# Two buffers for the rows and places of the filter, two slots for its input to stage D, and stage D over steps 1 to 12 of the loop instead of 2 to 13

## The diff under test

`rows` and `idx` get a second buffer each, chosen by the batch's parity; the copy of D(b) now waits for the writes of batch b-2, not b-1. POOL waits for the writes of a batch before it issues those of the next. Room is made by `scaled` with one buffer instead of two, `t_place` in the memory of `val`, and `c_in` with two slots instead of three. Stage D, its copies, transposes and logits come one step earlier, so the loop of PE has one step less. The loads of `c_in` come in another order among those of `b_in`: the last chunk of D is now issued behind the third chunk of the next batch's `b_in`. The loop over batches 2 to 4 on PE is unrolled.

```diff
@@ -327,7 +327,7 @@
     NS_C = 3
     NC = G // 4
     NS_A = 4
-    NS_D = 3
+    NS_D = 2
     U_CHUNKS = [(0, 4), (4, 12), (12, 20), (20, U)]
 
     WITH_A = 2
@@ -367,11 +367,11 @@
         a_out = a_all[0:PA]
         b_all = sb("b_in", [128, U, D])
         b_in = b_all[0:PB]
-        scaled = sb("scaled", [2 * HALF, 2, 2, 2, D])
+        scaled = sb("scaled", [2 * HALF, 2, 2, D])
         filtered = sb("filtered", [2 * HALF, 2, 2, D])
         c_in = sb("c_in", [PA, NS_D, 4 * D])
         c_out = sb("c_out", [PB, NS_C, 2, D])
-        rows = sb("rows", [PA, G, ROW])[:]
+        rows2 = sb("rows", [PA, 2, G, ROW])[:]
 
         end_rows = filters[0:PA, 0:G * ROW].rearrange("p (g r) -> p g r", r=ROW)
         row_t = sb("row_t", [128, 4, 4 * PA])
@@ -381,10 +381,23 @@
         mx, best, total = sb("mx", [PA, G]), sb("best", [PA, G]), sb("total", [PA, G])
         slot = sb("slot", [PA, G])
         shifted, val = sb("shifted", [PA, G, E]), sb("val", [PA, G, E])
+        t_place = val
         onehot, exps = sb("onehot", [PA, G, E]), sb("exps", [PA, G, E])
         scan = [sb(f"scan{i}", [128, G, E])[:] for i in range(2)]
-        t_place = sb("t_place", [PA, G, E])
-        idx, end_idx = sb("idx", [PA, G], I32), sb("end_idx", [PA, G], I32)
+        idx2, end_idx = sb("idx", [PA, 2, G], I32)[:], sb("end_idx", [PA, G], I32)
+
+        def rows_of(b, last=False):
+
+            if isinstance(b, int):
+                return end_rows if last or b == B - 1 else rows2[:, b % 2]
+            return rows2[:, bass.ds(b & 1, 1)].rearrange("p o g r -> p (o g) r")
+
+        def idx_of(t):
+
+            if isinstance(t, int):
+                return idx2[:, t % 2]
+            return idx2[:, bass.ds(t & 1, 1)].rearrange("p o g -> p (o g)")
+
         table_buf = table_buffers(nc, ctx, 0)
         halves = lambda x: x.rearrange("p (c f) -> p c f", c=2)
         in_stage = [halves(k["stage"][:, WALL + i * F:WALL + (i + 1) * F]) for i in range(2)]
@@ -506,14 +519,17 @@
                     rows_stored(b)
                     load_b(b, 0)
                 if d is not None:
+                    load_d(d, 2)
                     load_d(d, 3)
-                    load_d(d, 4)
                 if b is not None:
                     load_b(b, 1)
                 if d is not None:
+                    load_d(d, 4)
+                if b is not None:
+                    load_b(b, 2)
+                if d is not None:
                     load_d(d, 5)
                 if b is not None:
-                    load_b(b, 2)
                     load_b(b, 3)
 
             def beside_a(a, d):
@@ -570,20 +586,29 @@
                 load_d(B - 2, c)
             beside_bcd(None, B - 2)
             back_stored(B - 1)
-            for c in range(NC):
+            for c in range(NC - 1):
                 load_d(B - 1, c)
-            for i in range(6, 2 * E):
+            for i in range(6, 2 * PER):
+                load_turned(i)
+            load_d(B - 1, NC - 1)
+            for i in range(2 * PER, 2 * E):
                 load_turned(i)
 
         def gpsimd(pool):
             nc.gpsimd.memset(k["ones"][:], 1.0).then_inc(set_up, 1)
             nc.gpsimd.memset(k["zero_rows"][:], 0.0).then_inc(set_up, 1)
-            nc.gpsimd.memset(rows[:, :, D:], 0.0).then_inc(set_up, 1)
+            nc.gpsimd.memset(rows2[:, :, :, D:], 0.0).then_inc(set_up, 1)
             pool.wait_ge(set_up, 3)
 
             nc.gpsimd.memset(k["zero_rows"][:, TOKEN:TOKEN + 1], BIG).then_inc(set_up, 1)
             nc.gpsimd.memset(wg2[:], 0.0).then_inc(set_up, 1)
             nc.gpsimd.memset(wg[:], 0.0).then_inc(set_up, 1)
+
+            def landed(t):
+
+                for c in range(NC):
+                    pool.wait_ge(scattered[c], 16 * 4 * t)
+                    pool.sem_inc(passed, 1)
 
             def scatter(t, source, places, lo=0, hi=G):
                 pool.wait_ge(placed, t + 1)
@@ -607,8 +632,13 @@
                 for n in range(NB):
                     at = E * CAP + 128 * n
                     pool.dma_start(r[at:at + 128], k["zero_rows"][:]).then_inc(zeros_stored, 16)
-            with pool.Fori(0, B - 1) as b:
-                scatter(b, rows, idx)
+            scatter(0, rows2[:, 0], idx2[:, 0])
+            with pool.Fori(1, B - 1, 2) as b:
+                landed(b)
+                scatter(b, rows2[:, 1], idx2[:, 1])
+                landed(b + 1)
+                scatter(b + 1, rows2[:, 0], idx2[:, 0])
+            landed(B - 1)
             for t, lo, hi in HALVES:
                 scatter(t, end_rows, end_idx, lo, hi)
             for i in range(NC):
@@ -659,11 +689,11 @@
 
             def beside_bcd(b, d):
 
-                for i in range(1, UP + 3):
-                    if d is not None and 0 <= i - 3 < GP:
-                        copy_t(d, i - 3)
-                    if d is not None and i >= 5 and i % 2 == 1:
-                        copy_flat(d, (i - 5) // 2)
+                for i in range(1, UP + 2):
+                    if d is not None and 0 <= i - 2 < GP:
+                        copy_t(d, i - 2)
+                    if d is not None and i >= 4 and i % 2 == 0:
+                        copy_flat(d, (i - 4) // 2)
                     if d is None and i == A_AT:
                         beside_a(1, None)
                     if i <= UP:
@@ -732,35 +762,36 @@
                         dve.wait_ge(tables_in[i], 16 * 4)
                         dve.wait_ge(fi_signed, i + 1)
                 dve.wait_ge(b_done, UP * b + up + 1)
+                if past(b, 1) or up >= 1:
+                    dve.wait_ge(b_filtered, UP * b + up)
                 parts = p_b[up % 2][:].rearrange("p (c d) -> p c d", c=2)
                 both = lambda x: x.broadcast_to([2 * HALF, 2, D])
-                nc.vector.tensor_tensor(scaled[:, up % 2, 0], parts, fr[:, 0:2] if up == 0 else both(fr[:, up + 1:up + 2]),
+                nc.vector.tensor_tensor(scaled[:, 0], parts, fr[:, 0:2] if up == 0 else both(fr[:, up + 1:up + 2]),
                                         ALU.mult)
-                nc.vector.tensor_tensor(scaled[:, up % 2, 1], parts, both(fi[:, up:up + 1]),
+                nc.vector.tensor_tensor(scaled[:, 1], parts, both(fi[:, up:up + 1]),
                                         ALU.mult).then_inc(b_scaled, 1)
                 dve.wait_ge(b_scaled, UP * b + up + 1)
                 if past(b, 1) or up >= 2:
                     dve.wait_ge(c_done, UP * b + up - 1)
-                nc.vector.tensor_tensor(filtered[:, up % 2, 0], scaled[:, up % 2, 0, 0], scaled[:, up % 2, 1, 1],
+                nc.vector.tensor_tensor(filtered[:, up % 2, 0], scaled[:, 0, 0], scaled[:, 1, 1],
                                         ALU.subtract)
-                nc.vector.tensor_tensor(filtered[:, up % 2, 1], scaled[:, up % 2, 0, 1], scaled[:, up % 2, 1, 0],
+                nc.vector.tensor_tensor(filtered[:, up % 2, 1], scaled[:, 0, 1], scaled[:, 1, 0],
                                         ALU.add).then_inc(b_filtered, 1)
 
             def copy_d(b, gp):
                 dve.wait_ge(d_done, GP * b + gp + 1)
-                to = end_rows if isinstance(b, int) and b == B - 1 else rows
-                if to is rows and gp % 2 == 0 and past(b, 1):
-                    dve.wait_ge(scattered[gp // 2], 16 * 4 * b)
+                to = rows_of(b)
+                if gp % 2 == 0 and past(b, 2) and not (isinstance(b, int) and b == B - 1):
+                    dve.wait_ge(scattered[gp // 2], 16 * 4 * (b - 1))
                 nc.vector.tensor_copy(to[:, 2 * gp:2 * gp + 2, 0:D],
                                       p_d[:].rearrange("p (g d) -> p g d", g=2)).then_inc(d_copied, 1)
 
             def beside_bcd(b, d):
 
-                for i in range(UP + 1):
-                    if i < UP:
-                        filter_b(b, i)
-                    if d is not None and 0 <= i - 2 < GP:
-                        copy_d(d, i - 2)
+                for i in range(UP):
+                    filter_b(b, i)
+                    if d is not None and 0 <= i - 1 < GP:
+                        copy_d(d, i - 1)
 
             def logits_of(lo):
                 return p_l if lo == 0 else p_l_end
@@ -784,7 +815,7 @@
 
             def weigh_rows(t, lo=0, hi=G):
 
-                to = rows if hi - lo == G else end_rows
+                to = rows_of(t, hi - lo < G)
                 link = Chain(dve, gate_step, CHAIN_A * t, t + 1, SHIFT + CHOOSE)
                 link(nc.vector.tensor_copy(to[:, lo:hi, TOKEN:TOKEN + 1], tok[:, lo:hi].unsqueeze(2)))
                 link(nc.vector.tensor_scalar(tok[:, lo:hi], tok[:, lo:hi], float(N), None, ALU.add))
@@ -808,7 +839,7 @@
                 link = Chain(dve, place_step, place_base(t), t + 1, 1 + 2 * sum_rounds(hi - lo) + 3)
                 take_place(link, nc.vector, [x[:, 0:hi - lo] for x in scan], t_place[:, lo:hi], slot[:, lo:hi],
                            onehot[:, lo:hi], k["base"][0], hi - lo)
```

(18 more changed lines are left out.)

## What the kernel has to compute

```python
X = np.fft.rfft(x, axis=1)                      # x: 8 x 2496 x 256
y = np.fft.irfft(X * (filt_r + 1j * filt_i), n=2496, axis=1)
x = y.reshape(19968, 256)
# first mixture of experts: E = 8, F = 1024
logits = x @ w_gate;  e = argmax(logits)
gate = softmax(logits)[e]
x = gate * (relu(x @ w1[e]) @ w2[e])
# second one, of its own weights, for the rows with x @ w_skip > 0 alone
x = x + gate2 * (relu(x @ w12[e2]) @ w22[e2])
```

## Where the time went without the edit

| what | before |
|---|---|
| median of 3 runs | 2192.46 us (2188.82 to 2194.68) |
| the profiled execution | 2195.37 us, span 2193.6 us |
| PE busy | 1972.6 us (90%) |
| DVE busy | 1198.4 us (55%) |
| ACT, POOL busy | 631.7 us, 619.9 us |
| PE's share of the chain that ended last | 81% |

### Its profile

How to read it: one execution, slowest core, us unless ns; L and a number is a source line. 1 busy time by engine, 2 the same in 40 slices (tenths; PEclk the granted TensorE clock), 3 DMA queues, 4 the chain that set the end, 5 groups by cost and what they waited for, 6 DMA issues and landing times.

```text
span 2193.6 us, 44036 instructions
## 1 busy us (share of the span) xinstructions
PE 1972.6 (90%) x12561; PEld 1562.2 (71%) x12562; DVE 1198.4 (55%) x3121; ACT 631.7 (29%) x1126; POOL 619.9 (28%) x635
## 2 busy tenths in 40 slices
PE   5789899898865999999899999999997599999996
PEld 2344444444434999999799989999896488889885
DVE  2255556566643565565656565555655455553543
ACT  1323332332212232322323232232321233342422
POOL 1103224423361223332422332332333112121212
PEclk7878999998977999999999999999999799999998
DMA  8867667768452121221212121221112232232311
GB/s 252 268 198 226 202 191 236 245 178 254 127 178 82 50 72 54 72 68 48 78 58 76 42 82 53 68 66 57 39 40 90 67 104 92 85 123 67 100 30 49
DMA packets 160817, 245.14 MB, mean 112 GB/s; under 512 B 21499, under 2 KB 122096, under 8 KB 160767
## 3 DMA queue, kind: packets, MB, share of 16 engines
q1 hardware_dynamic: 105163, 157.90, 23.9%
q0 software_dynamic: 29760, 50.81, 7.1%
q10 hardware_dynamic: 25844, 35.79, 5.3%
HBM read 144.25 MB, written 126.64 MB: 123 GB/s over the span
## 4 chain that ended last, share of the span: by engine, by line
PE 81%; DMA 6%; DVE 5%; issue 5%; POOL 1%; ACT 1%; DVEq 1%; POOLq 0%; SPq 0%; ACTq 0%
PE mix_p_o L1612 30%; PE mix_p_h L1594 15%; PE mix_p_t L1594 15%; PE p_c L895 4%; PE p_d L905 4%; PE p_b L881 4%; PE mix_p_t L1583 3%; DMA a_dram<-a_out 2%; PE p_c L867 2%; PE p_t L917 1%; DMA region<-rows,idx 1%; PE p_l L931 1%; DMA c_dram<-c_out 1%; POOL region L594 1%; DVE scan L230 0%
## 5 line engine op out<-in xcount | busy, mean ns | idle before, releaser
L1612 PE MATMUL mix_p_o<-mix_w_hi,mix_h_hi 128*128 128x266 f32 (+1 forms) x1855 | 534.6, 288 | 17.6 <-DVE mix_rows L1544 7.8
L1612 PE MATMUL mix_p_o<-mix_w_hi,mix_h_lo 128*128 128x266 f32 (+1 forms) x1832 | 520.9, 284 | 0.0
L1612 PE MATMUL mix_p_o<-mix_w_lo,mix_h_hi 128*128 128x266 f32 (+1 forms) x1832 | 520.5, 284 | 0.0
L1349 POOL DMA_INDIRECT out<-mix_rows,mix_out_idx x252 | 249.3, 989 | 442.3 <-DVE mix_rows L1546 345.4
L1612 PEld LDWEIGHTS mix_p_o<-mix_w_hi,mix_h_hi 128*128 128x128 f32 x1855 | 349.5, 188 | 22.7 <-DVE mix_rows L1544 8.4
L1345 POOL DMA_INDIRECT region<-mix_rows,mix_next_idx x168 | 163.9, 975 | 653.1 <-DVE mix_rows L1544 608.5
L1612 PEld LDWEIGHTS mix_p_o<-mix_w_hi,mix_h_lo 128*128 128x128 f32 x1832 | 344.5, 188 | 2.5
L1612 PEld LDWEIGHTS mix_p_o<-mix_w_lo,mix_h_hi 128*128 128x128 f32 x1832 | 345.7, 189 | 0.0
L1405 ACT ACTIVATE mix_h_hi<-mix_p_h 128x512 fp32r<-128x512 f32 x252 | 150.5, 598 | 577.6 <-PE mix_p_h L1594 575.8
L594 POOL DMA_INDIRECT region<-rows,idx x168 | 170.8, 1017 | 384.6 <-issue 384.6
L1506 DVE SCALAR_TENSOR_TENSOR mix_h_lo<-mix_p_h,mix_h_hi 128x512 fp32r<-128x512 f32 x252 | 173.0, 689 | 80.4 <-ACT mix_h_hi L1405 74.3
(11 more groups left out here) (207 smaller groups left out, 2639.7 us busy)
## 6 DMA issues: line engine op xcount, KB each, us to landing
mix_xin<-region SPq DMA_DIRECT2D x65, 520.0 KB, 3.8
stage<-w SPq DMA_DIRECT2D x32, 1024.0 KB, 5.3
a_dram<-a_out SPq DMA_DIRECT2D x48, 416.0 KB
c_dram<-c_out ACTq DMA_DIRECT2D x104, 192.0 KB
c_in<-c_dram SPq DMA_DIRECT2D x48, 416.0 KB
stage<-x_t ACTq DMA_DIRECT2D x36, 416.0 KB
b_in<-a_dram SPq DMA_DIRECT2D x16, 768.0 KB, 5.8
region<-zero_rows SPq DMA_DIRECT2D x16, 520.0 KB, 3.3
```

The lines of the kernel that those rows point to most:

```text
L1349: pool.indirect_dma_start(out=out, out_offset=bass.IndirectOffsetOnAxis(ap=out_idx[:, par, n:n + 1], axis=0), in_=rows[:, par, n, Y:Y + D] ...
L1612: mm = nc.tensor.matmul(p_o[n % 2][:, 0:DX], h[:, f, tok], w[:, f], start=(f == 0 and i == 0), stop=(f == chunks - 1 and i == len(products ...
```

## Forecast, written ahead of the run

PE was taken to set the pace in the filter, with the two mixtures behind it untouched. 2192.5 - 12 (write waits) - 11 (tail) + 6 (late chunk) = 2175.5, so 2176 us, range 2162 to 2191.

## On the chip

About level: a run takes 0.28% more time than it did.

The change made the kernel slightly slower: 2203.3 us (median of 20 runs, 2194.59 to 2208.67) against 2196.48 us for the kernel before in the same number of runs (2188.82 to 2204.81). The ratio is 1.0028, with a 95% interval of 1.0018 to 1.0039.

What follows compares the result with a forecast made beforehand.

Steps and rivals of the forecast that it cites:

- The gain of the second buffer: Copy out of stage D in the filter: no longer waits for the previous batch's indirect writes, 12 us off.
- The gain of the shorter tail: Between last C matmuls and next stage A: transposes fall beside last C, 1.6 us in each of seven passes, 11 us off.
- The cost of the late chunk: Last chunk of c_in, issued behind a b_in load: PE waits some 1 us in each of six passes, 6 us back.
- The way to the other side: Late c_in chunk shares DMA engines, lands 5 us late each pass, drops PE's clock: 2203 us; slower had chance 0.06.

## Looking back

### Why the prediction was wrong

The prediction was 2176 us, in a range of 2162 to 2191, with a chance of 0.82 for faster and 0.06 for slower by over 0.3%. The kernel took 2203.3 us, 1.0028 of the time before. The sum started from 2192.5 us, the median of three runs of the kernel before; over twenty runs it is 2196.5 us, but this 4 us is not what made the forecast wrong.

**The main cause of the outcome is one load that stands behind a wait it does not need.** Stage D's input `c_in` comes in six chunks, and each serves two groups of D's matmuls. With two slots instead of three, the third one, chunk 2, can no longer be loaded while PE runs stage A. In SP's order it came behind the wait for stage A's stores to land and behind a load of `b_in`. In one pass (stage A of one batch, then B and C of another beside D) it went out at 350.20 us, though its slot was free at about 340 us. PE stood idle for it 6.39, 7.13, 7.63 and 5.34 us in four passes, and behind the gap of 7.63 us the granted clock was 0.50 (1.2 GHz), where a pair of D matmuls took 2.03 us and not 1.11. With this one load issued ahead of that wait, and all else of the change as it was, the kernel took 2178.0 us (0.9923 of before): from 0.28% slower to 0.77% faster.

**The gain of the second buffer: the mechanism was right.** The prediction took 12 us off for DVE's copy to `rows`, which waited for the indirect writes of the batch before. In the profile after, that wait is 0 where it was 15.3 us. With chunk 2 issued ahead of the stores' wait, the last chunk ahead of the third load of `b_in`, and stage D on its old steps, so that the buffers are the main difference from the kernel before, it took 2177.9 us beside 2197.4 (0.9926), some 16 us. So 12 us was, if anything, too little. The sum had no term for the clock: behind the wait for the writes it was 0.66 (346 to 351 us of the kernel before). But it had been 0.50 from 338 to 342 us, ahead of most of that wait, so how much of the low clock is due to the wait is not shown.

**The gain of the shorter tail: over-sized.** The tail is the time of PE between the last C matmuls of a pass and the next stage A. The prediction took off 1.6 us in each of seven passes, 11 us. The timeline of the kernel after:

```profile
392.17 1.11 PE L926 MATMUL p_c<-filtered,mc 64*96 64x256 f32 x8 [0.15 <-ACT c_out L673]
...
394.94 0.37 PE L970 MATMUL p_l<-ident,flat 128*104 128x32 f32 x2 [1.05 <-ACT flat L688]
395.14 5.31 PE L898 MATMUL p_c<-stage,ma 104*104 104x512 f32 x11
```

That is 395.14 - (392.17 + 1.11) = 1.86 us where it was 3.17 us (317.94 - 314.77): 1.3 us in a pass. And the early D brought a wait of its own that the prediction did not see. In the last round of B and C no stage A lies ahead of D, so the first chunk of `c_in`, which must wait for C's last store, is wanted a step too soon: 8.2 us of idle PE, against 4.6 us for DVE at that place with D on its old steps. Net, an estimate from these waits leaves 7 x 1.3 - 3.6 = 5.5 us. The measured worth, from 0.9926 with D on its old steps to 0.9905 with the early D, both with the loads in time, is some 5 us with overlapping intervals: no gain of the early D is shown beyond the noise.

**The cost of the late chunk: the step that failed.** The prediction said that against the gains "stands the last chunk of c_in", some 1 us in each of six passes, and put every other load of `c_in` at nothing. For that chunk it was about right: its waits were 0.3 to 1.6 us in the passes, and with it alone put forward the kernel took 1.0013 of before instead of 1.0028, about 3 us, with overlapping intervals. But it looked only at the chunk whose place the diff changes against `b_in` late in the loop. It did not ask what had hidden the third chunk until then. In the kernel before, chunk 2 was issued during stage A (at 326.48 us, wanted at 358.79), and the first load behind the stores' wait was chunk 3, wanted two groups of D later. SP's order in the diff, the wait `rows_stored`, then `load_b`, then `load_d(d, 2)`, shows the new place. The timeline of before shows when that wait ends: SP issued the load of `b_in` at 347.82 us, 29.9 us after stage A began at 317.94 us. In the kernel after, with D a step early and free of the wait for the indirect writes, the fifth group of D was due at 349.78 us (357.41 - 7.63), 29.8 us after stage A began. That is well before a load issued at that time can land: this one took 7.17 us. The late chunk cost 26.5 us of waits in four passes, where the prediction had 6 us for all loads; issued in time, with nothing else changed, it gave 25 us back (2203.3 to 2178.0 us).

**The way to the other side was of the right kind, and its number was luck.** The prediction named a last chunk that lands 5 us late in each pass, since it shares the DMA engines with other transfers, and drops the clock, and 2203 us for it. It gave a slower kernel a chance of 0.06. A late chunk and a lower clock did come, but with chunk 2, and because it was issued late. That 2203 is also the measured time is chance.

**The parts of the change pull against each other.** On the kernel before, the early stage D alone made it slower (2210.3 us, 1.0054), since it met the wait for the indirect writes a step sooner (40.1 us and not 15.3) and waited 9.55 us for the first chunk of `c_in` in the last round of B and C; which of the two costs more was not taken apart. The two buffers with the late loads and D on its old steps were a small gain (0.9971); the early D on top of them took it away (1.0028), since the late chunk was then wanted a step sooner; with the loads in time the early D did no harm that is shown (0.9905 against 0.9926). Adding the worth of each part by itself gives no forecast here. What stays open is the effect of a third slot of `c_in` beside the two buffers of rows, which wasn't tried, and the split of the 16 us between the second buffer and the other parts of that kernel (the order of the loads, the loop of PE unrolled, the single buffer of `scaled`).

### What to carry to other kernels

When a ring of load buffers loses a slot, write down for each load when its slot becomes free, what the issuing engine must wait for ahead of it, and when it is wanted; a load that was hidden by the lost slot can land behind a wait that was made for other data. Read when that wait ends in the profile of before, not only how long loads take. And when a change removes the wait that held a stage back, the stage comes sooner and every input of it must come sooner too, so look at the next wait in line before adding up gains.

### What the runs showed of the hardware that was not expected

A load of 416 KB was 11.5 us old when PE could use it (issued at 330.51 us, used at 342.03 us), and 13 us in another kernel (322.87 to 335.94 us), with the DMA share at 0.89 to 0.92 there. The same load, issued only once stage A's stores had landed, took 7.17 us (from 350.20 us), so issuing it some 10 us sooner brought the data less than 10 us sooner. The prediction had 3.1 us for its bytes on top of a load of 768 KB that landed in 5.7 us. In that part of a pass stage A's stores, C's stores, the loads of `x` and the indirect writes share the DMA engines. The median of the 768 KB loads over the whole kernel rose from 5.8 to 7.3 us from before to after, with all but the same bytes moved (245.14 and 245.27 MB).
